# Attention by pairs of heads: nine query tiles a pair, values stationary, splits on the Pool engine

## The diff under test

Only attention and the layout of its inputs change. The host hands in q and k of each pair of heads already transposed, with each row of q and k twice (rows 0 to 63 and 64 to 127). The 64-row tails of the two heads are packed in one tile, so a pair has nine tiles (144 in all); the packed q has zeros where the other head's rows stand, and k of the second head is rotated so that its tail is in front. The five elementwise steps that split q and k for each head of the next pair run on the Pool, and so does the threshold of each tile. The maximum is written negated and is the exponential's bias; the mask step also sums the row, which gives the denominator. The score banks are three pairs. The values (64 columns of a head) become the stationary operand and 288 columns of transposed probabilities the moving one, with the heads of the pair in the upper and lower 64 PSUM partitions; the products of a pair are issued in pieces in the first six tiles of the next one. Their result is copied to SBUF by ScalarE, transposed back by TensorE and scaled by VectorE. In the diff most of the removed lines are left out.

```diff
-        q_nat = [m.sb(f"q_nat{i}", [P, QT, HD]) for i in range(2)]
-        k_dup = [m.sb(f"k_dup{i}", [P, QT, 2 * HD]) for i in range(2)]
...
+        prob = [m.sb(f"prob{i}", [P, 2 * SEQ]) for i in range(2)]
+        pT = [m.sb(f"pT{i}", [P, 2, FULL, SEQ]) for i in range(2)]
+        pT_tail = [m.sb(f"pT_tail{i}", [P, QW]) for i in range(2)]
+        o_sb = m.sb("o_sb", [P, QW])
...
+        def slot(t):
+            return ps[:, 2 * (t % SLOTS3):2 * (t % SLOTS3) + 2, 0:KH]
...
         @block.gpsimd
+            def threshold(g, t):
+                wait_alone(pool, max_done, tile_no(g, t) + 1, passed)
+                s = t % SLOTS3
+                nc.gpsimd.tensor_scalar(thr[:, s:s + 1], neg_max[:, s:s + 1], -1.0, neg_tau[:], ALU.mult, ALU.add)\
+                    .then_inc(thr_done, 1)
+
+            def split(g, par, n):
+                h, part = n // 5, n % 5
+                done = 10 * (g - 1) + n
+                q, k = q_raw[par][:, h, :], k_raw[par][:, h, :]
+                if part == 0:
+                    nc.gpsimd.tensor_scalar(q, q, tau_ok[:], HD ** -0.5, ALU.mult, ALU.mult).then_inc(prep_step, 1)
+                elif part == 1:
+                    wait_alone(pool, prep_step, done, passed)
+                    nc.gpsimd.tensor_scalar(q_st[par][:, h, :], q, low_rows[:], 1.0, ALU.mult, ALU.mult).then_inc(prep_step, 1)
+                elif part == 2:
+                    wait_alone(pool, prep_step, done, passed)
+                    st = q_st[par][:, h, :]
+                    nc.gpsimd.tensor_tensor(st, q, as_f32(st), ALU.subtract).then_inc(prep_step, 1)
+                elif part == 3:
+                    nc.gpsimd.tensor_copy(k_hi[par][:, h, :], k).then_inc(prep_step, 1)
+                else:
+                    wait_alone(pool, prep_step, done, passed)
+                    nc.gpsimd.tensor_tensor(k_lo[par][:, h, :], k, as_f32(k_hi[par][:, h, :]), ALU.subtract)\
+                        .then_inc(prep_step, 1)
+
+            def pair(it, par, first=False, last=False):
+                g = 2 * it + par
+                more = not (last and par == 1)
+                for t in range(TPP):
+                    if more or t + 1 < TPP:
+                        threshold(*step_of(g, t, 1))
+                    if more:
+                        if t == 0:
+                            wait_alone(pool, qk_loaded[1 - par], 32 * it + 32, passed)
+                            if not (first and par == 0):
+                                wait_alone(pool, scores_done, TPP * g, passed)
+                        for n in ((0, 1) if t == 0 else (t + 1,)):
+                            split(g + 1, 1 - par, n)
...
         @block.tensor
+            def scores(g, par, t, first=False):
+                tau_ = tile_no(g, t)
+                if t < 2:
+                    if first and par == 0:
+                        pe.wait_ge(first_step, 5 * t + 5)
+                    else:
+                        pe.wait_ge(prep_step, 10 * (g - 1) + 5 * t + 5)
+                if not (first and par == 0 and t < SLOTS3):
+                    pe.wait_ge(prob_done, tau_ - SLOTS3 + 1)
+                    back = (t - SLOTS3) % TPP
+                    if closes_unit(back):
+                        pe.wait_ge(tail_copied, unit_no(g if t >= SLOTS3 else g - 1, back) + 1)
                 for half in range(2):
-                    for r, kT in enumerate((kT_hi, kT_lo)):
-                        last = nc.tensor.matmul(s_bank(n % 2)[:, half, :], qT[i][:, j * P:(j + 1) * P],
-                                                kT[i][:, half * KH:(half + 1) * KH], start=(r == 0), stop=(r == 1))
+                    a, b = half * KH, (half + 1) * KH
+                    if t < PACK:
+                        cols = slice(t // 2 * P, t // 2 * P + P)
+                        for r, kT in enumerate((k_hi, k_lo)):
+                            last = nc.tensor.matmul(slot(t)[:, half, :], q_st[par][:, t % 2, cols],
+                                                    kT[par][:, t % 2, a:b], start=(r == 0), stop=(r == 1))
+                    else:
+                        cols = slice(FULL * P, QW)
+                        for r, kT in enumerate((k_hi, k_lo)):
+                            nc.tensor.matmul(slot(t)[:, half, :], q_st[par][:, 0, cols], kT[par][:, 0, a:b],
+                                             start=(r == 0), stop=False)
+                        e = min(b, FULL * P)
+                        for r, kT in enumerate((k_hi, k_lo)):
+                            last = nc.tensor.matmul(slot(t)[:, half, 0:e - a], q_st[par][:, 1, cols],
+                                                    kT[par][:, 1, TAIL + a:TAIL + e], start=False, stop=(r == 1 and e == b))
+                            if e < b:
+                                last = nc.tensor.matmul(slot(t)[:, half, e - a:KH], q_st[par][:, 1, cols],
+                                                        kT[par][:, 1, 0:TAIL], start=False, stop=(r == 1))
                 last.then_inc(scores_done, 1)
...
+            def transposes(g, par, t):
+                u = unit_slot(par, t)
+                pe.wait_ge(prob_done, tile_no(g, t) + 1)
+                if closes_unit(t):
+                    nc.tensor.transpose(tail_ps(t), prob[u][:, FULL * P:QW], ident[:]).then_inc(tail_T, 1)
+                a = QW if t % 2 else 0
+                pe.wait_ge(main_copied, tile_no(g, t))
                 for kt in range(FULL):
+                    last = nc.tensor.transpose(main_ps[:, kt * P:(kt + 1) * P],
+                                               prob[u][:, a + kt * P:a + (kt + 1) * P], ident[:])
+                last.then_inc(main_T, 1)
+
+            def values(g, it, par, half, kt, first=False):
+                if kt == 0:
+                    wait_alone(pe, main_copied, TPP * g + (6, TPP)[half], passed)
+                    if half == 0:
+                        wait_alone(pe, v_loaded[par], 16 * it + 16, passed)
+                        if not first:
+                            wait_alone(pe, norm_done, 2 * g, passed)
+                    else:
+                        wait_alone(pe, o_copied, 2 * g + 1, passed)
+                if kt == FULL:
+                    wait_alone(pe, tail_copied, UPP * g + (3, UPP)[half], passed)
+                for h in range(2):
+                    out = o_ps[h * HD:(h + 1) * HD, :]
+                    if kt < FULL:
+                        nc.tensor.matmul(out[:, 0:KH], v_sb[par][:, FULL * h + kt, :],
+                                         pT[par][:, h, kt, half * KH:(half + 1) * KH], start=(kt == 0), stop=False)
+                    elif half == 0 or h == 0:
+                        last = nc.tensor.matmul(out[:, 0:KH], v_sb[par][:, 2 * FULL + h, :],
+                                                pT_tail[par][:, half * KH:(half + 1) * KH], start=False, stop=True)
+                    else:
+                        n = FULL * P - KH
+                        nc.tensor.matmul(out[:, 0:n], v_sb[par][:, 2 * FULL + h, :],
+                                         pT_tail[par][:, KH:FULL * P], start=False, stop=False)
+                        last = nc.tensor.matmul(out[:, n:KH], v_sb[par][:, 2 * FULL + 2, :],
+                                                pT_tail[par][:, SEQ:QW], start=False, stop=True)
+                if kt == FULL:
+                    last.then_inc(pv_done, 1)
...
+            VALUES = (((0, 0), (0, 1)), ((0, 2), (0, 3)), ((0, 4),), ((1, 0), (1, 1)), ((1, 2), (1, 3)), ((1, 4),))
+            def pair(it, par, first=False, last=False):
+                g = 2 * it + par
+                late = it if par else it - 1
+                for t in range(TPP):
+                    before = not (first and par == 0)
+                    if t > 0:
+                        transposes(g, par, t - 1)
+                    elif before:
+                        transposes(g - 1, 1 - par, PACK)
+                    pieces = VALUES[t] if before and t < len(VALUES) else ()
+                    for x in pieces[:1]:
+                        values(g - 1, late, 1 - par, *x, first=first)
+                    if not (last and par == 1 and t + 2 >= TPP):
+                        scores(step_of(g, t, 2)[0], parity(par, t, 2), (t + 2) % TPP, first and t + 2 < TPP)
+                    for x in pieces[1:]:
+                        values(g - 1, late, 1 - par, *x, first=first)
+                    if before and t == 6:
+                        out_main(g - 1)
+                    if before and t == 7:
+                        out_tail(g - 1)
...
         @block.scalar
+            def exponent(g, par, t):
+                tau_ = tile_no(g, t)
+                act.wait_ge(max_done, tau_ + 1)
+                if not isinstance(tau_, int) or tau_ >= 2:
+                    act.wait_ge(prob_done, tau_ - 1)
+                s = t % SLOTS3
+                nc.scalar.activation(expo[(par + t) % 2][:].rearrange("p (a c) -> p a c", a=2), slot(t), ACT.Exp,
```

(261 more changed lines are left out.)

319 lines of the change are left out of this document (114 added, 205 removed).

## What the kernel has to compute

```python
def _attn_ref(q, k, v, tau):               # q, k, v: (4, 8, 576, 64)
    scale = 1.0 / np.sqrt(q.shape[-1])
    scores = scale * np.matmul(q, k.transpose(0, 1, 3, 2))
    thresh = np.max(scores, axis=-1, keepdims=True) - tau
    scores = np.where(scores >= thresh, scores, -1000000000.0)
    scores = scores - np.max(scores, axis=-1, keepdims=True)
    attn = np.exp(scores)
    attn = attn / (np.sum(attn, axis=-1, keepdims=True) + 1e-09)
    return np.matmul(attn, v)

def reference(**kwargs):
    x = attn_out.transpose(0, 2, 1, 3).reshape(B * S, H * D)   # 2304 x 512
    x = _moe_ref(x, ...)                   # top 2 of 8 experts, 512 -> 1024 -> 512
    return _moe2_ref(x, ...)               # (x@w1 * x@w2) @ w3 @ w_out
```

## The kernel as it stood

| | before |
|---|---|
| time, median of three runs | 1333.76 us |
| profiled execution, its span | 1329.4 us |
| PE busy over the span | 1271.9 us (96%) |
| DVE / ACT / POOL busy over the span | 564.0 / 563.1 / 318.9 us |
| products of probabilities and values (L328), PE | 1600 instructions, 201.9 us busy |
| transposes of probabilities (L314, L315), PE | 800, 98.1 and 43.8 us busy |
| HBM | 88 GB/s over the span |

### One profiled run, no edit

The page is one execution under the profiler, slowest core; times in us unless marked ns, Lnnn a source line. Parts: engine busy times, 40 slices in busy tenths (PEclk is TensorE's granted clock), DMA queues, the critical chain, the costliest instruction groups (busy, mean ns, idle before and its releaser), DMA issues. The chain is left out here.

```text
span 1329.4 us, 23577 instructions
## 1 busy us (share of the span) xinstructions
PE 1271.9 (96%) x8240; PEld 1184.1 (89%) x8240; DVE 564.0 (42%) x1150; ACT 563.1 (42%) x1133; POOL 318.9 (24%) x308
## 2 busy tenths in 40 slices
PE   6999999999999997999999999999984999999999
PEld 6999999999998986989989898998964999999998
DVE  5888878788886474212112121221205212312311
ACT  4666666666665702433333333333324222212221
POOL 1001001101100302446545454554444000000000
PEclk9999999999999997999999999999996999999999
DMA  3234324312222336432323433232326011020100
GB/s 66 50 83 107 82 68 112 92 44 58 71 49 68 99 107 199 154 122 100 126 89 116 166 106 129 88 126 105 109 94 222 9 64 56 16 71 28 43 24 24
DMA packets 128685, 117.71 MB, mean 89 GB/s; under 512 B 84816, under 2 KB 94032, under 8 KB 128656
## 3 DMA queue, kind: packets, MB, share of 16 engines
q1 hardware_dynamic: 121856, 95.03, 23.1%
q0 software_dynamic: 6800, 22.29, 5.1%
HBM read 95.27 MB, written 22.02 MB: 88 GB/s over the span
## 5 line engine op out<-in xcount | busy, mean ns | idle before, releaser
L328 PE MATMUL ps<-v_one,pT 128*128 128x96 f32 x1600 | 201.9, 273 | 0.5
L328 PEld LDWEIGHTS ps<-v_one,pT 128*128 128x128 f32 x1600 | 193.0, 192 | 3.5 <-issue 3.4
L984 POOL TENSOR_TENSOR e_w_lo<-k_w_raw,e_w_hi 128x512 fp32r<-128x512 f32 (+1 forms) x97 | 160.8, 1674 | 76.7 <-ACT e_w_hi L1055 75.8
L1036 PE MATMUL ps<-e_xT_hi,e_w_hi 128*128 128x320 f32 x512 | 158.9, 310 | 0.2 <-issue 0.2
L1036 PE MATMUL ps<-e_xT_lo,e_w_hi 128*128 128x320 f32 x512 | 158.8, 310 | 0.0
L1036 PE MATMUL ps<-e_xT_hi,e_w_lo 128*128 128x320 f32 x512 | 158.8, 310 | 0.0
L1109 DVE SCALAR_TENSOR_TENSOR e_hT_lo<-ps,e_hT_hi 128x320 fp32r<-128x320 f32 x128 | 62.4, 492 | 199.8 <-ACT e_hT_hi L1076 190.3
L454 DVE SCALAR_TENSOR_TENSOR prob<-ps,bias_thr,expo 128x576 f32<-128x576 f32 x160 | 130.3, 815 | 26.1 <-ACT expo L388 20.0
L1251 PE MATMUL ps<-g_xT_hi,g_w_hi 128*128 128x384 f32 x384 | 129.9, 338 | 3.5 <-DVE g_g_sb L1354 2.1
L395 ACT ACTIVATE pT<-ps 128x512 f32<-128x512 f32 x160 | 95.6, 598 | 86.8 <-PE ps L315 86.8
L442 DVE TENSOR_REDUCE row_max<-ps 128x1 f32<-128x576 f32 x160 | 120.6, 754 | 26.2 <-PE ps L304 24.0
(11 more groups left out here) (186 smaller groups left out, 2415.0 us busy)
## 6 DMA issues: line engine op xcount, KB each, us to landing
k_w_raw<-in_moe_w SPq DMA_DIRECT2D x18, 2048.0 KB
k_dup<-in_k SPq DMA_DIRECT2D x64, 128.0 KB, 2.3
g_y_rows<-y_scratch SPq DMA_DIRECT2D x10, 768.0 KB, 6.0
k_raw<-x_scratch SPq DMA_DIRECT2D x18, 256.0 KB, 2.8
out<-g_o_sb SPq DMA_DIRECT2D x18, 256.0 KB, 2.0
q_nat<-in_q SPq DMA_DIRECT2D x32, 128.0 KB, 2.2
v_one<-in_v SPq DMA_DIRECT2D x32, 128.0 KB, 2.2
x_scratch<-e_x_rows SPq DMA_DIRECT2D x16, 256.0 KB, 2.3
```

The lines of the kernel that those rows point to most:

```text
L328: last = nc.tensor.matmul(o_ps[:, j * VW:(j + 1) * VW], pT[n % 2][:, kt, :], v_one[i][:, kt, :], start=(kt == 0), stop=(kt == QT - 1))
L984: nc.gpsimd.tensor_tensor(lo[:, c, :], raw[:, c, :], as_f32(hi[:, c, :]), ALU.subtract).then_inc(lo_sem, 1)
L1036: last = nc.tensor.matmul(ps[:, 2 * (f % 2) + half, 0:HALF], w[:, c, f * P:(f + 1) * P], x[:, c, cols], start=(c == 0 and r == 0), stop=(c ...
```

## Measured

The kernel now needs 3.3% less time.

The changed kernel takes 1288.57 us, median of four runs (1287.7 to 1290.57), against 1332.78 us before. The ratio is 0.9672, with a 95% interval of 0.9659 to 0.9685. It is faster by 44 us, where 1240 us was predicted: the direction holds, and the gain is a little under half of the 93 us forecast.

A forecast was written before the change was run, and what follows sets the result against it. Attention was taken as bound by TensorE; 18.5 us a pair with the heads overlapping or 22.8 without, plus some 18 us for drain and start, gave 1228 or 1296 us. Predicted 1240 us with queue losses, range 1200 to 1300.

The forecast's parts named there:

- TensorE bounds attention: In attention before the change, TensorE was taken as the bound, busy 97.64 of 100 us at full clock.
- A product of 288 columns costs 0.5 us: Value products in attention: twice the two-instruction price, 0.5 us each, so 10.5 us for a pair's 21.
- The two heads side by side, put at even odds: Value products of two heads overlap on different column halves, 5.3 us a pair instead of 10.5; about equally likely as not.
- The forecast's case without the overlap: Attention with the two heads' value products not overlapping: 22.8 us a pair, attention 383 us, kernel 1296 us; about even chance.
- 18.5 us a pair with overlap: Attention's time for a pair of heads if their value products overlap, giving attention about 315 us and the kernel 1228.
- an allowance of 12 us for full queues: Some loss to full queues added to the overlap case's 1228 us, making 1240 us the likeliest time.
- What the sum left out: The sum priced a pair in attention from instruction spacing: TensorE 16.5 to 21.7 us, the other engines following closely.
- The base: Attention before the change: some 26 us for each of 16 pairs, ending about 420 us; new drain and start some 18.
- The way to a slower result: Pool steps in attention at 2307 ns for 512 elements: 26.5 us a pair, kernel 1355 us; chance of slower 0.06.

## Afterwards

### Why the prediction was wrong in its size

**The outcome and its cause.** The change made the kernel 44 us faster (1332.8 to 1288.6 us) because attention was bound by TensorE's queue, 98% busy, and the change shortens that queue: a pair of heads went from 25.5 to 23.0 us in the steady part. It drops the 20 transposes of q and k of a pair, needs fewer transposes of probabilities as a pair has nine tiles for ten, and replaces 50 value products of 96 columns by 21 (19 of 288 columns, one of 224 and one of 64), of which two run at a time on the two halves of the array's columns. The side-by-side running carries the gain: with six of the ten couples of products (one product for each head) forced on the same columns, the kernel took 1330.2 us, as long as before. It would have gained nearly twice as much but for one scheduling fault. The last of the ten splits on the Pool stood behind the threshold of the next pair's first tile; the next scores waited up to 1.8 us for it in each of 15 pairs, and after 11 of these waits the granted clock fell to 0.5, the lower level of 1.2 GHz, for some 3.4 us. With the splits one tile earlier the kernel took 1248.5 us, 82 us less than the kernel before (1330.8 us beside it), and the clock stayed at 1.00.

**TensorE bounds attention: right.** Before the change it was 97.6 of 100 us busy. In the changed kernel it was busy only 90% of the time, as it waited for the Pool. With the splits early it was 96% busy, and with six of ten value couples left out besides, 52 us more went, so it is still the bound of the tiles that carry values.

**A product of 288 columns costs 0.5 us: right, by a guess.** The forecast had no row for it and took twice the price of a product of 96 columns. The measured price is 0.48 us, by the 0.48 us that a couple gained in length on the same columns (0.64 to 1.12 us). The Trainium skill, in "FP8 and Floating Point Precision", TensorE Precision Notes, says that true FP32 takes four passes through the array; the trace fits that, as an fp32r matmul of the same 288 columns starts 0.13 us after its neighbour, and 0.48 us is 3.7 times as long.

**The two heads side by side, put at even odds: they do run so.** The forecast's case without the overlap gave 1296 us, 7 us from the result, but that is luck: its reason does not hold. The Trainium skill, in "TensorEngine Tiling (Array Packing)", Key Properties, states that different tiles can load weights and multiply in parallel; the runs agree, with 0.49 us for a further couple and 0.48 us for one product.

**The step that failed: 18.5 us a pair with overlap.** It was 23.0 us. The forecast counted the Pool's work as a sum, 17 us a pair, saw that it fits in the period, and left it off the path, so the wait for it stood at nothing. The sum was even too high: its own prices, 866 and 452 ns for 320 elements, give 11.8 us of splits and not 15, and the steps measured 793, 793, 1551, 662 and 1410 ns a head, with nine thresholds of 265 ns 12.8 us a pair. But order, not load, made it late: the engine was idle 1.1 us just ahead of the threshold that the last split stood behind. With the splits early a pair took 20.2 us, so 2.8 of the 4.5 us that were missing hang on that order: 1.6 us are the wait and 1.2 us the low clock behind it. The kernel then took 1248.5 us, within 9 us of the forecast of 1240 us, but in part by luck: a pair was still 1.7 us, 27 us over 16 pairs, above the 18.5 us, and an allowance of 12 us for full queues and an end of attention taken 6 us too early made up for most of it.

**What the sum left out: the clock.** It took TensorE at full clock throughout. In the changed kernel the granted clock was 0.94 over 200 us of attention, and 0.52 in the stretch behind a wait; a pair with such a stretch took 23.2 to 23.6 us, one without it 21.8 us. The Trainium skill tells of the like in "TensorE: Matmul & The Clock Gate", HAM oscillation: in a loop that waits 3 to 5 us for data in each round, the next round starts on the low clock every time. The trace agrees in part: here the waits were 1.8 us, and the low clock came behind 11 of 15.

**What the sum left out: the visits.** Products with 64 stationary columns stand in ten separate places of a pair. With four of these visits merged into their neighbours the kernel took 1272.5 us, 16 us less, 0.25 to 0.27 us a visit. Ten visits at that price are an estimated 2.5 to 2.7 us a pair, enough for the 1.7 us that were missing with the splits early. The Trainium skill, in "TensorEngine Tiling (Array Packing)", Key Properties, says that changing the tiling mode drains TensorE; the gap fits that, though no run separates the drain from other costs of the switch.

**The base: nearly right.** The period before was taken as some 26 us; by the stores it was 25.5 us. The start and the end were put at 18 us together; they came to 384.5 - 16 x 23.0 = 16.5 us. The end of attention before was taken at 420 us, but its last main store went out at 426.3 us.

**The way to a slower result did not come.** It had the Pool's splits at 2307 ns for 512 elements, the price of a later stage. The Pool ran 640 elements in 1551 ns.

### What to carry to other kernels

When work moves to an engine with room, do not stop at its load. Ask for each consumer which item in that engine's order comes last, and what that item stands behind; an in-order queue that mixes urgent small steps with background work can make the next round's first input wait for this round's last result. A wait of TensorE is also dearer than its length where the clock falls behind it, and products on part of the array's columns are best issued in a few long runs.

### What the hardware showed beside this

**A sum beside the mask.** The sum over a row that the mask step now writes costs VectorE a second instruction of 83 ns, and the mask itself stays at 809 ns (815 before).

**A small VectorE step that ends with the Pool's.** The step that adds 1e-9 to the 128x9 sums took 619 ns in the median and 165 ns at the least. The timelines of the changed kernel and of the kernel with the splits one tile earlier show it beside the Pool's split:

```profile
207.19 0.79 POOL L271 TENSOR_SCALAR q_st<-a_q_raw,low_rows 128x640 fp32r<-128x640 f32 x1
207.39 0.62 DVE L518 TENSOR_SCALAR rden<-den 128x9 f32<-128x9 f32 x1
```

```profile
203.82 1.55 POOL L275 TENSOR_TENSOR q_st<-a_q_raw,q_st 128x640 fp32r<-128x640 f32 x1
204.04 1.36 DVE L518 TENSOR_SCALAR rden<-den 128x9 f32<-128x9 f32 x1
```

It starts some 0.2 us after the Pool's step and ends 0.03 us behind it, at 208.01 and at 205.40 us. So it is in 14 of its 16 executions in either kernel, whether the Pool's step lasts 0.79 or 1.55 us; in the last two pairs, with no split beside it, it takes 165 ns. It looks held until the Pool's step is over. The mask (804 to 819 ns) and the maximum (745 to 759 ns) show no such stretch, though splits run beside them too.

**Two clocks, one matmul.** With the clock low an fp32r matmul of 288 columns starts 0.24 us after its neighbour (194.81 to 195.05 us in the changed kernel), at full clock 0.13 us.
